# Pad rows after the final count, and two weight splits moved, in a fused attention and expert kernel

### What does this kernel compute?

```python
def _attn_ref(r, k, v, w, u):
    for t in range(S):
        cur = np.einsum('bhd,bhe->bhde', u[None] * kt, vt)
        y[:, :, t] = np.einsum('bhd,bhde->bhe', rt, state + cur)
        state = wt[:, :, :, None] * state + np.einsum('bhd,bhe->bhde', kt, vt)

def _moe_ref(x, w_in, w_out, g_ln):
    h = x @ w_in
    e = np.exp(h - np.max(h, axis=-1, keepdims=True))
    solu = h * e / (np.sum(e, axis=-1, keepdims=True) + 1e-09)
    mu = np.mean(solu, axis=-1, keepdims=True)
    var = np.mean((solu - mu) ** 2, axis=-1, keepdims=True)
    return ((solu - mu) / np.sqrt(var + 1e-06) * g_ln) @ w_out

def _moe2_ref(x, w_gate, w1, w2):
    logits = x @ w_gate
    expert_idx = np.argmax(logits, axis=1)
    gate_w = softmax(logits)[np.arange(N), expert_idx]
    for e in range(E):
        mask = expert_idx == e
        out[mask] = gate_w[mask, None] * (np.maximum(x[mask] @ w1[e], 0.0) @ w2[e])
```

### What was edited?

The pad rows of each expert become 128 instead of 384 and are placed behind the final count, four experts from SyncE's queue and four from ScalarE's. The last scatter no longer waits for them; the first loads of stage two do. The matmul that counted the first 11 chunks goes. VectorE does five of the six pieces of the second expert's w1 (all but the last high part and the last two low parts) inside step 13, in two places, rather than after the table. The first expert's split, four parts at once in steps 8 and 11, is done two parts at a time at the end of steps 7, 8, 10 and 11.

```diff
--- before.py
+++ after.py
@@ -28,6 +28,7 @@
 SLOT = 4 * WSZ
 PIECE = 512
 NP = WSZ // PIECE
+FIRST = {7: (0, 1), 8: (2, 3), 10: (4, 5), 11: (6, 7)}
 
 
 def view(x, at, dims):
@@ -137,7 +138,7 @@
                  "lnt_done", "lnt_copied", "lnt_split", "x2_done", "x2_copied",
                  "lmax_ready", "nlmax_ready", "is_max", "scored", "best_ready", "hot_ready", "gexp_done", "gate_sum", "gate_ready",
                  "rank_done", "rank_copied", "counted", "pj_ready", "pair_counted", "pos_summed", "pos_ready", "id_ready",
-                 "pad_cnt_done", "cnt_done", "padrow_ready", "pad_tile_out", "padpos_ready", "pads_out", "tab_step", "table_ready",
+                 "cnt_done", "padrow_ready", "pad_tile_out", "padpos_ready", "pads_out", "tab_step", "table_ready",
                  "raw_in", "first_low", "w_part_done", "w1_split", "w2_split",
                  "xst_done", "xst_high", "xst_split", "up_done", "relu_done", "hrt_done", "hrt_high", "hrt_split",
                  "down_done", "y_ready", "id_kept")
@@ -166,6 +167,13 @@
         def lane(g, n, hh, q, b):
 
             return RKW[g % 2][rows(hh), n, (q * B + b) * C:(q * B + b + 1) * C]
+
+        def pad_rows(eng, experts):
+
+            eng.wait_ge(s["padpos_ready"], 1)
+            for e in experts:
+                row = eng.value_load(PADPOS[0:1, e:e + 1], min_val=0, max_val=E * CAP - P)
+                eng.dma_start(xs[bass.ds(row, P), :], PADROW).then_inc(s["pads_out"], 16)
 
         def ln_bank(m, k):
 
@@ -262,11 +270,7 @@
             sp.wait_ge(s["kv_done"], NG)
             weights(1)
 
-            sp.wait_ge(s["padpos_ready"], 1)
-            for e in range(E):
-                row = sp.value_load(PADPOS[0:1, e:e + 1], min_val=0, max_val=E * CAP - 3 * P)
-                sp.dma_start(xs[bass.ds(row, 3 * P), :].rearrange("(t p) x -> p t x", p=P),
-                             PADROW.unsqueeze(1).to_broadcast([P, 3, XW])).then_inc(s["pads_out"], 16)
+            pad_rows(sp, range(E // 2))
             sp.wait_ge(s["xst_done"], 1)
 
             for e in range(2, E):
@@ -341,8 +345,6 @@
 
             def scatter(c):
 
-                if c == NG - 1:
-                    pool.wait_ge(s["pads_out"], 16 * E)
                 for i in range(2):
                     m = 2 * c + i
                     pool.wait_ge(s["x2_copied"], m + 1)
@@ -394,18 +396,14 @@
                         pool.wait_ge(s["consts_f"], 1)
                 if g + 1 < NG:
                     diagonal(g + 1)
-                if g == 8:
-                    for i in range(4):
-                        weights_low(i)
-                if g == 11:
-                    for i in range(4, 8):
-                        weights_low(i)
                 if 1 <= g <= NG:
                     spread(t0)
                 if c >= 0:
                     scatter(c)
                 if 1 <= g <= NG:
                     spread(t0 + 1)
+                for i in FIRST.get(g, ()):
+                    weights_low(i)
 
 
             def row_of(j):
@@ -442,6 +440,7 @@
             pool.wait_ge(s["table_ready"], 1)
             first_rows = [row_of(j) for j in range(4)]
             pool.wait_ge(s["pad_tile_out"], 16)
+            pool.wait_ge(s["pads_out"], 16 * E)
             for p in range(2):
                 pool.wait_ge(scattered[p], 32 * len(range(p, NT // 2, 2)))
             for q in range(4):
@@ -648,6 +647,27 @@
                     dve.wait_ge(scattered[c % 2], 32 * (c // 2))
                 nc.vector.tensor_copy(POS[c % 2][:, :], POSF[:, :]).then_inc(s["pos_ready"], 1)
 
+            def split(parts, slot, n):
+
+                def high(i):
+                    a = slice(i * PIECE, (i + 1) * PIECE)
+                    nc.vector.tensor_copy(part(slot, n, 0)[:, a], raw(n)[:, a]).then_inc(s["w_part_done"], 1)
+
+                def low(i):
+                    a = slice(i * PIECE, (i + 1) * PIECE)
+                    dve.wait_ge(s["w_part_done"], parts + (i + 1))
+                    return nc.vector.tensor_tensor(part(slot, n, 1)[:, a], raw(n)[:, a], part(slot, n, 0)[:, a].bitcast(f32), ALU.subtract)
+
+                def pieces(first, last):
+                    for i in range(first, last):
+                        high(i)
+                        if i:
+                            low(i - 1)
+                    if last == NP:
+                        low(NP - 1).then_inc(s["w2_split" if n else "w1_split"], 1)
+
+                return pieces
+
             for g in range(NG + 2):
                 t0, t1, p1, c = 2 * g - 2, 2 * g - 1, 2 * g - 3, g - 2
                 now, here, last_one = g < NG, 1 <= g <= NG, 2 <= g
@@ -668,9 +688,16 @@
                     win_low(0)
                 if here:
                     state_add(g - 1)
+                if g == NG + 1:
+                    dve.wait_ge(s["raw_in"], 96)
+                    dve.wait_ge(s["h_done"], NT)
+                    split(8, 1, 0)(0, 2)
                 if last_one:
                     ln_low(p1, 0)
                     ln_low(p1, 1)
+                if g == NG + 1:
+                    dve.wait_ge(s["sc_ready"], NT)
+                    split(8, 1, 0)(2, NP - 1)
                 if 1 <= g < NG - 1:
                     bonus(g + 1)
                 if g == 1:
@@ -720,9 +747,6 @@
                     solu(t1)
                 if last_one:
                     route2(c)
-                if g == NG:
-                    dve.wait_ge(s["pad_cnt_done"], 1)
-                    nc.vector.tensor_tensor(PADPOS[:, :], PL[:, 0:E], ECAP[:, :], ALU.add).then_inc(s["padpos_ready"], 1)
                 if g == 0:
                     bonus(1)
                     centre()
@@ -735,8 +759,8 @@
                 ins.then_inc(s["tab_step"], 1)
                 dve.wait_ge(s["tab_step"], n[0])
 
-            dve.wait_ge(s["consts_f"], 1)
             dve.wait_ge(s["cnt_done"], 1)
+            nc.vector.tensor_tensor(PADPOS[:, :], PM[0][:, 0:E], ECAP[:, :], ALU.add).then_inc(s["padpos_ready"], 1)
             cnt = CNT
             link(nc.vector.tensor_copy(cnt[:, :], PM[0][:, 0:E]))
 
@@ -760,29 +784,10 @@
             nc.vector.tensor_copy(TAB[:, :, :], TABF[:, :, :])
             nc.vector.tensor_copy(ENDI[:, :], END[:, :]).then_inc(s["table_ready"], 1)
 
-            def split(parts, slot, n):
-
-                def high(i):
-                    a = slice(i * PIECE, (i + 1) * PIECE)
-                    nc.vector.tensor_copy(part(slot, n, 0)[:, a], raw(n)[:, a]).then_inc(s["w_part_done"], 1)
-
-                def low(i):
-                    a = slice(i * PIECE, (i + 1) * PIECE)
-                    dve.wait_ge(s["w_part_done"], parts + (i + 1))
-                    return nc.vector.tensor_tensor(part(slot, n, 1)[:, a], raw(n)[:, a], part(slot, n, 0)[:, a].bitcast(f32), ALU.subtract)
-
-                high(0)
-                for i in range(1, NP):
-                    high(i)
-                    low(i - 1)
-                low(NP - 1).then_inc(s["w2_split" if n else "w1_split"], 1)
-
-            dve.wait_ge(s["raw_in"], 96)
-            dve.wait_ge(s["h_done"], NT)
+            split(8, 1, 0)(NP - 1, NP)
             dve.wait_ge(s["x2_done"], NT)
-            split(8, 1, 0)
             dve.wait_ge(s["raw_in"], 128)
-            split(8 + NP, 1, 1)
+            split(8 + NP, 1, 1)(0, NP)
             dve.wait_ge(s["table_ready"], 1)
             with dve.Fori(0, E // 2 - 1) as m:
                 for k in range(2):
@@ -791,11 +796,11 @@
                     dve.wait_ge(s["up_done"], end)
                     dve.wait_ge(s["raw_in"], 128 * m + (64 * (2 + k) + 32))
                     fence(dve)
-                    split(4 * NP * m + (8 + 2 * NP * (1 + k)), k, 0)
+                    split(4 * NP * m + (8 + 2 * NP * (1 + k)), k, 0)(0, NP)
                     dve.wait_ge(s["down_done"], end)
                     dve.wait_ge(s["raw_in"], 128 * m + 64 * (3 + k))
                     fence(dve)
-                    split(4 * NP * m + (8 + 2 * NP * (1 + k) + NP), k, 1)
+                    split(4 * NP * m + (8 + 2 * NP * (1 + k) + NP), k, 1)(0, NP)
 
         @block.scalar
         def _(act):
@@ -945,12 +950,6 @@
                     ln_high(p1, 1)
                 if here:
                     exp(t0)
-                if g == 8:
-                    for i in range(4):
-                        first_high(i)
-                if g == 11:
-                    for i in range(4, 8):
-                        first_high(i)
                 if 2 <= g <= NG:
                     x_high(t1)
                 if here:
@@ -964,6 +963,9 @@
                     exp(t1)
                 if here:
                     square(t1)
+                for i in FIRST.get(g, ()):
+                    first_high(i)
+            pad_rows(act, range(E // 2, E))
 
             def rows_high(j, par):
 
@@ -1211,10 +1213,6 @@
                     levels(g, 0)
                 if g == 0:
                     warm(PH[:, 512:1024], 8)
```

(4 more changed lines are left out.)

### What did one profiled run look like?

How to read it: one execution, slowest core, us unless ns; L and a number is a source line. 1 busy time by engine, 2 the same in 40 slices (tenths; PEclk the granted TensorE clock), 3 DMA queues, 4 the chain that set the end, 5 groups by cost and what they waited for, 6 DMA issues and landing times.

```text
span 803.7 us, 25258 instructions
## 1 busy us (share of the span) xinstructions
PE 732.8 (91%) x10138; PEld 634.6 (79%) x10139; DVE 479.3 (60%) x842; ACT 300.1 (37%) x575; POOL 360.2 (45%) x393
## 2 busy tenths in 40 slices
PE   6989999999999997999989746999999999999993
PEld 3678788887888886787878614999999999989993
DVE  6997888888888887888875470346263446400000
ACT  4243333243332433242344302444444444444441
POOL 6723241514424154533152253466565556655552
PEclk9899999999999999999999977999999999999998
DMA  8440322404053040512003635244336433111100
GB/s 323 161 140 3 140 94 68 160 13 150 28 212 127 36 160 2 200 60 101 23 2 109 229 116 168 84 136 151 125 108 186 134 118 114 37 39 37 39 27 10
DMA packets 32952, 83.80 MB, mean 104 GB/s; under 512 B 3738, under 2 KB 16325, under 8 KB 31328
## 3 DMA queue, kind: packets, MB, share of 16 engines
q1 hardware_dynamic: 27232, 66.50, 24.1%
q0 software_dynamic: 5632, 15.99, 6.1%
HBM read 68.08 MB, written 15.78 MB: 104 GB/s over the span
## 4 chain that ended last, share of the span: by engine, by line
PE 38%; issue 24%; POOL 17%; DVE 11%; ACT 3%; POOLq 2%; DMA 1%; DVEq 0%; ACTq 0%
PE PH L1123 10%; POOL LNT L440 8%; PE PM L1156 6%; PE PL L1035 6%; POOL out_rows L425 3%; PE PL L1067 3%; POOL RKW L417 2%; DVE NMAX L581 2%; DVE T L532 2%; DVE RKW L525 2%; DVE HE L592 2%; PE PL L1051 2%; PE PH L1314 2%; PE PL L1336 2%; PE PL L1095 1%
## 5 line engine op out<-in xcount | busy, mean ns | idle before, releaser
L1336 PE MATMUL PL<-WB,LNT 128*128 x744 | 137.2, 339 | 2.4 <-POOL LNT L440 2.4
L1314 PE MATMUL PH<-WB,XT 128*128 x558 | 138.1, 400 | 0.9 <-POOL XT L432 0.9
L1123 PE MATMUL PH<-WB,XT 128*128 128x512 f32 x432 | 117.9, 419 | 18.2 <-DVE XT L574 15.4
L1336 PEld LDWEIGHTS PL<-WB,LNT 128*128 128x128 f32 x744 | 128.1, 188 | 2.6 <-issue 2.6
L767 DVE CAST WB<-RAW 128x512 fp32r<-128x512 f32 x84 | 45.7, 558 | 128.1 <-PE PH L1314 82.8
L1314 PEld LDWEIGHTS PH<-WB,XT 128*128 128x128 f32 x558 | 102.4, 188 | 24.1 <-issue 1.2
L440 POOL TENSOR_TENSOR LNT<-HE,LNT 128x512 fp32r<-128x512 f32 x62 | 83.7, 1368 | 69.9 <-ACT HE L992 69.9
L1156 PE MATMUL PM<-WB,LNT 128*128 128x394 f32 x576 | 112.2, 347 | 1.1 <-DVE LNT L604 1.1
L1123 PEld LDWEIGHTS PH<-WB,XT 128*128 128x128 f32 x432 | 80.8, 196 | 40.5 <-DVE XT L574 21.0
L1156 PEld LDWEIGHTS PM<-WB,LNT 128*128 128x128 f32 x576 | 102.9, 188 | 3.1 <-issue 1.3
L525 DVE TENSOR_TENSOR RKW<-RKW,T 112x1024 f32<-112x1024 f32 x60 | 88.0, 1467 | 19.7 <-PE PL L1035 19.6
(11 more groups left out here) (162 smaller groups left out, 1037.8 us busy)
## 6 DMA issues: line engine op xcount, KB each, us to landing
RAW<-in_w SPq DMA_DIRECT2D x32, 768.0 KB, 4.5
RKW<-in_rkw SPq DMA_DIRECT2D x12, 1024.0 KB, 5.3
RAW<-in_rk_rows SPq DMA_DIRECT2D x12, 768.0 KB, 4.3
RKW<-xs POOLq DMA_DIRECT2D x33, 193.0 KB, 2.7
RKW<-in_rkw SPq DMA_DIRECT2D x12, 512.0 KB, 6.3
xs<-A SPq DMA_DIRECT2D x8, 579.0 KB, 5.3
V<-in_v SPq DMA_DIRECT2D x12, 384.0 KB, 6.6
RKW<-in_w_in SPq DMA_DIRECT2D x1, 1536.0 KB, 9.6
```

Of the source, the lines that this page charges most:

```text
L1123: last = nc.tensor.matmul(PH[:, 512 * half:512 * half + 512], XT[m % 2][x][:, k * P:(k + 1) * P], WIN[w][:, k, 512 * half:512 * half + 512 ...
L1314: last = nc.tensor.matmul(PH[:, 512 * half:512 * half + 512], XST[x][:, k * P:(k + 1) * P], WB[:, bass.ds(off + (w * WSZ + k * F + 512 * h ...
L1336: last = nc.tensor.matmul(PL[:, F + 512 * par:F + 512 * par + DM], HRT[x][:, k * P:(k + 1) * P], WB[:, bass.ds(off + ((2 + w) * WSZ + k * ...
```

### How fast was the old version?

| what | value |
|---|---|
| median of 3 runs | 811.16 us (808.78 to 811.4) |
| the profiled execution's own time | 805.31 us |
| its span in the profile | 803.7 us |
| TensorE busy | 732.8 us, 91% |
| VectorE busy | 479.3 us, 60% |
| ScalarE busy | 300.1 us, 37% |
| GpSimd busy | 360.2 us, 45% |
| TensorE from 471.7 to 487.5 us | 0.00 us busy |

### What was predicted before the run?

It took a chain of transfers at the join of the two stages, with TensorE standing still, to bound the kernel where most of the change acts. 811.2 - 13.5 - 0.5 - 3 = 794 us, between 788 and 801.

### Did it help?

The kernel now needs 2.4% less time.

The changed kernel took 791.01 us (median of 4 runs, 788.79 to 791.89) against 811.28 us for the kernel before in the same comparison; the ratio is 0.976, with a 95% interval of 0.9723 to 0.9798. It is faster, and the time lies inside the range that was given. The two profiled spans are 803.7 and 787.2 us, 16.5 us apart.

The account below looks back on a forecast made before the run.

Parts of the forecast that it names:

- The last scatter freed from the pads: At the join: the last two scatters, late behind pads and a held GpSimd copy, can go at 462 to 465.5.
- The join, forecast at 13.5 us: Between final count and stage two's first rows: first transpose near 474 instead of 487.5, saving 13.5 us.
- the landing of the pads: At the join: last pad transfer issued near 467.5 to 469.5, landed by 470 to 472.
- Two queues: At the join: pads start near 463.5, four to a queue, 1.0 to 1.6 us between issues.
- The moved w1 split costs nothing in step 13: Step 13, VectorE: the five pieces of w1 fit in its idle time and cost nothing.
- The spread split: Stage one: four pairs of low parts cost 5 us in place of 8.5 for two blocks, 3 us saved.
- The mechanism I gave for the blocks: Stage one: the first expert's split in one block delays GpSimd's small operations, 5.6 us, second block about 3.
- The half microsecond of clock at the join: At the join: a shorter TensorE pause may give back half a microsecond of low clock.

### Why was the prediction right, and where its terms were off?

The kernel is faster for two reasons that act in different places. At the join of the two stages TensorE stood still for a chain of transfers. The change brings the first rows to it 15.1 us behind the final count in place of 25.5, which is 10.4 us. In stage one the work between the same two events takes 174.5 us in place of 181.5, which is 7.0 us. Together 17.4 us of the measured 20.3 (811.28 to 791.01); 811.28 - 17.4 = 793.9 lies inside the interval of the ratio (788.8 to 794.9). The other 2.9 us belong to nothing that the change does in the traces: the profiled execution of the kernel before was 6.0 us faster than its median, that of the changed kernel 2.2 us.

That the forecast of 794 us came so near is in part luck. I had 13.5 us from the join, 3 from stage one and 0.5 from the clock, 17 in all; the traces have 10.4, 7.0 and nothing, 17.4 in all. The join was 3.1 us too high and stage one 4.0 us too low, and the two errors cancel.

- **The last scatter freed from the pads: right.** It started late because it waited for the pads, and then because GpSimd's tiny copy was held while VectorE ran the second expert's split. That is shown: with only the split of w1 moved ahead, the copy took 3.7 us in place of 7.8 and in both cases ended within 0.05 us of the split's end. In the changed kernel it runs ahead of the count and takes 0.2 us, and the last two scatters go 1.0 and 3.4 us behind the count.
- **The join, forecast at 13.5 us, gave 10.4.** The term that was off is the landing of the pads: I had them landed 8 to 10 us behind the count, it was 11.5 (455.75 to 467.27). I took 1.0 to 1.6 us between issues, which was right (the last was issued 5.7 us behind the count, within my 5.3 to 7.3), and then 2.5 us for the last to land; it took 5.8. Two queues filled the DMA engines, at 267 to 361 GB/s, until 464, and a tail of a few packets ran until 467. I had reckoned with the issues and not with the bytes, although before the change the pads ran at 0.36 MB/us (362 GB/s from 456.8 to 466.8). The 0.8 us from the landing to the first load, which I left out, make most of the rest. My interval for 384 rows was misread too, without effect: eight issues in 12.7 us are seven intervals of 1.76 us, not 1.6. With 384 rows in place of 128, all else as changed, the join took 21.65 us: 6.6 of the 10.4 us come from fewer bytes, 3.8 from the new order, the freed scatter and the second queue together.
- **Two queues, which I counted in: worth 0.4 us in the trace.** With all eight pads on one queue, the join took 15.5 us, and the kernel 793.42 us, which the intervals do not tell apart from the changed kernel. Its profile has another 2.9 us behind the join, where the granted clock was 0.50 for the first 5 us; whether the one queue brought that is open.
- **The moved w1 split costs nothing in step 13: right.** From the scatter of the last chunk but one to the count it is 9.71 us before (452.29 to 462.00) and after (446.04 to 455.75), and also with the split put back behind the table. It also brings nothing there: put back in the changed kernel, the time was 791.79 us. Alone on the kernel before it was worth 4.2 us in the trace, through the held copy, which the new order removes anyway. The two gains overlap; they don't add.
- **The spread split, forecast at 3 us, gave 7.0.** With this part alone on the kernel before, stage one was 7.0 us shorter and the kernel took 803.58 us against 811.11. Before the change the eight parts of that split ran in two blocks of four, in steps 8 and 11, and after it in four pairs. I took 5.6 and 3 us for the two blocks and 5 for the four pairs. The blocks cost 5.5 us (a step of 39.9 us against 34.3) and 4.6, so the second was worth 1.6 more than I took. The pairs cost 3.2 us in all. Those of steps 7 and 8 stand in front of the product for the next chunk and cost 1.05 us each, as I said (VectorE waited 1.0 us for the product). That of step 10 has no product behind it, but it stretched an operation of VectorE on 1024 elements from 1.23 to 2.48 us, and TensorE waited 1.1 us. That of step 11 cost nothing. The rest of the miss is my rounding of 3.5 to 3.
- **The mechanism I gave for the blocks was not the right one.** I had them delay GpSimd's small operations for the scale. TensorE never waited for these. In the first block's step it waited 2.30 us (0.66 in a plain step) for x, since ScalarE's four high parts of 3.02 us stood ahead of its copy. It waited 2.25 us for the one-hot tile, since three of VectorE's operations took 2.9 us longer in all beside GpSimd's low parts (1.60 us in place of 0.17 for one of them). And behind these waits its clock was granted at 0.50, and nine matmuls took 3.89 us in place of 2.35: of the block's 5.5 us, 1.5 are the clock. In the changed kernel the clock stays at 1.00 in these steps. The waits and the clock were read, not isolated: no kernel moved only the high or only the low parts.
- **The half microsecond of clock at the join did not come.** The pause of TensorE fell from 15.8 to 5.4 us, but its first 18 matmuls of stage two took 4.55 us before and 4.56 after, and the rest of the span is 316.2 and 316.4 us. The length of the pause did not decide the clock behind it: the first 5 us were at 0.50 behind pauses of 15.7 us (the first expert's split alone) and 5.9 us (one queue), and at 0.66 to 0.72 behind pauses of 15.8, 12.0, 11.7, 5.4 and 4.3 us in the others.

### What carries over to other kernels?

When one engine's block of work is moved out of another's way, ask what that other engine waits for behind it: a saving reached by two routes counts once. For transfers that gate a start, reckon with issue, bytes and the last packets' tail, and cut bytes before adding queues. And four long helper operations in a row on ScalarE and GpSimd cost 5.5 us in one step, 1.5 of them by the lower clock behind the waits, where two at a time cost about 1 us or nothing.

### What did the runs show of the hardware?

- GpSimd can be held off by a whole train of VectorE operations, not only by one: casts and subtractions of 512 columns, back to back, kept a copy of one column waiting for 7.8 us. The other way round, beside GpSimd's subtractions a VectorE operation of 16 elements took 1.60 us in place of 0.17, and one of 64 elements 1.25 in place of 0.22.
- The issue of GpSimd's plain loads was not held by the same train: 2.62 us for four, with it and without.
- TensorE's waits of about 2 us inside stage one were followed by some 3 us at a granted clock of 0.50 (from about 310 to 313 us, behind waits of 2.30 and 2.25 us), so that these waits cost 1.5 us more than they lasted. It was the same in the second block's step (waits of 0.53 and 2.52 us, then nine matmuls in 3.90 us). A single wait of 1.71 us, in the changed kernel, was not followed by it.
- Transfers that fill the DMA engines end in a tail that a wait for the last byte pays for in full: 5 to 8 GB/s for 2 us with two queues and 128 rows, and 63, 40 and 31 GB/s in the half microseconds from 468.0 to 469.5 with one queue and 384 rows (the kernel before). So the tail does not need two queues. The last of eight transfers took 5.8 us to land behind full engines, and 2.2 us with engines about half busy.
- The runs of the kernel before spread from 805.1 to 814.6 us over 19, with a mean granted clock of 0.975 in the three at 805 us and 0.965 in those above 812. Between kernels, the profiles show such a difference at the start. Between 50 and 100 us the granted clock was 0.97 for the profiles before and after the change, whose scatters of the same step came at 246.2 and 246.9 us. It was 0.93, 0.90, 0.84, 0.84 and 0.78 for the five others, and the scatter came at 248.0, 249.1, 251.8, 252.2 and 256.0 us (0.50 of the clock is the lower level, 1.2 GHz of 2.4). With one queue, and with the first expert's split alone, TensorE also ran the first 5 us behind the pause at 0.50, and its second up product took 6.01 us where the others took 4.46; the stretch behind the first transpose was 319.1 and 319.3 us, and 316.2 to 316.6 in the other five. Differences of a few microseconds between kernels are therefore read from event to event inside a span.
